# Two expert layers behind a masked attention: x times W_in by seven half-size products on 512-token chunks, with the summed weights streamed from DRAM

## The chip, the core and the metric

The kernel runs on one core of a Trainium2 chip. The time is device microseconds of one execution on that core. Inside the core TensorE (PE) multiplies, VectorE (DVE), ScalarE (ACT) and GpSimd (POOL) work on elements, and the queue on SyncE (SP) issues the DMAs.

## What is computed

Softmax attention with a threshold (4 batches, 8 heads, 576 tokens, head size 64) gives x, 2304 tokens by 512. Two expert layers follow, cut from the reference:

```python
def _moe_ref(x, w_in, w_out):
    h = x @ w_in                       # 2304x512 @ 512x2048
    g = h * np.clip(h + 3.0, 0.0, 6.0) / 6.0
    return (g @ w_out)                 # 2304x2048 @ 2048x512
def _moe2_ref(x, w_in, w_out):
    h = x @ w_in
    g = h - np.tanh(h)
    return (g @ w_out)
x = _moe_ref(x=x, **moe_kwargs)
return _moe2_ref(x=x, **moe2_kwargs)
```

## The kernel before

The attention goes over 16 pairs of heads (`pairs`), nine units each. While it runs, GpSimd splits the weights of the first expert, one block of 128 rows or columns a pair, into a rounded part and a rest (`win_hi`, `win_lo`, `wout_hi`, `wout_lo`), all of which stay in SBUF. Every fp32 product of the expert layers is three matmuls of the reduced type fp32r: hi times hi, hi times lo, lo times hi.

The tokens then run in six chunks of 384 (`CH`) through layer one and again through layer two. In a chunk, a step f stands for 128 of the 2048 hidden columns. `hidden(C, f)` (line 416) is 12 matmuls of 384 columns: four blocks of the inner size 512, three passes each, with the weights as the stationary side. ScalarE applies relu or tanh (lines 685, 688), VectorE forms g (842, 845), ScalarE rounds it to `g_hi` (693), VectorE takes the rest `g_lo` (847), and `contract(C, f, layer)` (line 498) multiplies by W_out: 12 matmuls of 384 columns in layer one (line 518), 9 of 512 columns in layer two (line 521), where g is the stationary side. TensorE issues `hidden(C, f + 2)` ahead of `contract(C, f)`, so each g has one more step's matmuls as cover. Each engine runs its own list in program order and waits on semaphores; nothing reorders the lists, and all DMAs stand in SP's list.

In the last chunk of layer one the second expert's weights are loaded and split in the place of the first's (`load_w2_in`, line 285, and line 292 on SP; lines 705 and 709 on ScalarE; 826 and 831 on VectorE).

Of the kernel before, what the change touches and what calls it, by code (L numbers as in the profile page):

```python
# [5 lines left out]
ALU = mybir.AluOpType  # L28
# [7 lines left out]
X_STEP = 4  # L36

# [21 lines left out]
def program(nc, batches, qT, kT, v, tau, w1_in, w1_out, w2_in, w2_out, out):  # L59
# [19 lines left out]
    CH = 384  # L79
    CHUNKS = TOK // CH  # L80
    TB = CH // P
    OW = HD + 1
    OCOL = PADDED - BANK
    assert UNITS == STEPS and 2 * TAIL == P and TOK % CH == 0 and 2 * HD == P and FB == PAIRS and KB == H // 2
    scale = float(HD) ** -0.5
    assert scale == 0.125

    with ExitStack() as whole:
# [7 lines left out]
        win_hi = keep("win_hi", [P, FB, KB, P], F32R)  # L96
        win_lo = keep("win_lo", [P, FB, KB, P], F32R)
        wout_hi = keep("wout_hi", [P, FB, D], F32R)
        wout_lo = keep("wout_lo", [P, FB, D], F32R)
        xT = keep("xT", [P, KB, TOK])  # L100
        xT_flat = xT[:].rearrange("p k t -> p (k t)")
# [5 lines left out]
        with ExitStack() as stage:  # L107
# [23 lines left out]
            w_raw = sb("w_raw", [P, D])  # L131
            scores = stage.enter_context(nc.psum_tensor("scores", [P, 2, 2, BANK], F32))
            turned = stage.enter_context(nc.psum_tensor("turned", [P, 2, 2 * BANK], F32))
        with ExitStack() as stage:
            def sb2(name, shape, dt=F32):
                return stage.enter_context(nc.sbuf_tensor(name, shape, dt))

            x_hi = sb2("x_hi", [P, KB, CH], F32R)
            x_lo = sb2("x_lo", [P, KB, CH], F32R)
            g = sb2("g", [P, 2, CH])  # L140
            g_hi = sb2("g_hi", [P, 2, CH], F32R)
            g_lo = sb2("g_lo", [P, 2, CH], F32R)
            rows = sb2("rows", [P, TB, D])
            win_raw2 = sb2("win_raw2", [P, 2, KB, P])
# [24 lines left out]
        x_hi_ready, x_lo_ready, x_used = sem("x_hi_ready"), sem("x_lo_ready"), sem("x_used")  # L169
        h_ready, act_ready, g_ready = sem("h_ready"), sem("act_ready"), sem("g_ready")  # L170
        g_hi_ready, g_lo_ready, g_used = sem("g_hi_ready"), sem("g_lo_ready"), sem("g_used")
        y_ready, y_taken = sem("y_ready"), sem("y_taken")
        w2_in_loaded = [sem("w2_in_loaded0"), sem("w2_in_loaded1")]
        w2_out_loaded = [sem("w2_out_loaded0"), sem("w2_out_loaded1")]
        w2_in_hi, w2_out_hi = sem("w2_in_hi"), sem("w2_out_hi")
        w2_in_split, w2_out_split = sem("w2_in_split"), sem("w2_out_split")
        rows_stored = [sem(f"rows_stored{t}") for t in range(TB)]

        def pairs(eng, emit):

            emit(0, 0, True, False)
            with eng.Fori(0, PAIRS // 2 - 1) as t:
                emit(2 * t + 1, 1, False, False)
                emit(2 * t + 2, 0, False, False)
            emit(PAIRS - 1, 1, False, True)

# [37 lines left out]
        def _(sp):  # L224
# [25 lines left out]
            def load_w_in(i):  # L250
                if not (isinstance(i, int) and i == 0):
                    sp.wait_ge(w1_split, 2 * i)
                sp.dma_start(w_raw[:], w1_in[bass.ds(i, 1)].rearrange("o p k c -> (o p) (k c)")
                             ).then_inc(w1_loaded, 16)
# [6 lines left out]
            load_w_in(0)  # L261

            def pair(i, par, first, last):
                if not first:
# [4 lines left out]
                sp.wait_ge(w1_split, 2 * i + 1)  # L269
                sp.dma_start(w_raw[:], w1_out[bass.ds(i * P, P), :]).then_inc(w1_loaded, 16)  # L270
                if not last:
# [3 lines left out]
                    load_w_in(i + 1)  # L275

            pairs(sp, pair)


            sp.wait_ge(x_written, PAIRS)  # L280
            sp.wait_ge(w1_split, 2 * FB)
            def load_w2_in(f):
                if f >= 2:
                    sp.wait_ge(w2_in_split, f - 1)
                sp.dma_start(win_raw2[:, f % 2], w2_in[f]).then_inc(w2_in_loaded[f % 2], 16)

            load_w2_in(0)
            load_w2_in(1)
            for f in range(FB):
                if f >= 2:  # L290
                    sp.wait_ge(w2_out_split, f - 1)
                sp.dma_start(wout_raw2[:, f % 2], w2_out[f * P:(f + 1) * P, :]
                             ).then_inc(w2_out_loaded[f % 2], 16)
                if f + 2 < FB:
                    load_w2_in(f + 2)

            with sp.Fori(0, CHUNKS) as c:
                for t in range(TB):

                    sp.wait_ge(y_taken, KB * CHUNKS + TB * c + t + 1)  # L300
                    sp.dma_start(out[bass.ds(c * CH + t * P, P), :], rows[:, t, :]
                                 ).then_inc(rows_stored[t], 16)
            for t in range(TB):
                sp.wait_ge(rows_stored[t], 16 * CHUNKS)


        @block.gpsimd
        def _(pool):
# [30 lines left out]
            def block_of(t, i):  # L339

                dims = "f c" if len(t.shape) == 3 else "f k c"
                return t[:].rearrange(f"p {dims} -> p ({dims})")[:, bass.ds(i * D, D)]
# [12 lines left out]

            def pair(i, par, first, last):
# [3 lines left out]
                split_w(block_of(win_hi, i), block_of(win_lo, i), 2 * i)  # L360
                if not last:
                    pool.wait_ge(w1_split, 2 * i + 1)
                    q_lo(2 * i + 2, 0)
                    k_lo(2 * i + 2, 0)
                split_w(block_of(wout_hi, i), block_of(wout_lo, i), 2 * i + 1)
# [538 lines left out]
```

## Time and profile before

| | us |
|---|---|
| median of 3 runs (lowest, highest) | 1167.92 (1167.55, 1169.36) |
| the profiled execution, its own time | 1167.71 |
| its span, first to last instruction | 1165.9 |
| TensorE busy in it | 1150.3 |
| VectorE, ScalarE, GpSimd busy | 582.1, 498.2, 225.8 |

The profile and the trace come from that one execution. A busy time is the union of an engine's instructions, and matmul rows overlap each other, since each row holds the matmul's whole way through the array; how often one starts is read from consecutive start times.

### The profile page before, as it was taken

The page shows a single profiled execution, that of the slowest core. Times are in us where ns is not written, and L with a number is a line of the kernel's source. Part 1 is how long each engine was busy: PE and PEld are TensorE (multiplying, and loading weights), DVE is VectorE, ACT ScalarE, POOL GpSimd, SP SyncE. Part 2 cuts the span into 40 slices and gives each one's busy share as a digit, 9 for nine tenths or more (in the row PEclk, how much of TensorE's full clock was granted, in tenths as well). Part 3 has the DMA queues.
Part 4 walks back from the last instruction along what each step waited for, and adds up shares of the span by engine and source line. Part 5 has one row for each costly group of instructions (what it writes and reads, how often), then busy time and mean ns, then how long its engine had stood idle before and what let it go on. Part 6 is the DMA issues. An engine that isn't in the chain of part 4 may idle for free.

```text
span 1165.9 us, 20134 instructions
## 1 busy us (share of the span) xinstructions
PE 1150.3 (99%) x7200; PEld 1102.8 (95%) x7200; DVE 582.1 (50%) x1282; ACT 498.2 (43%) x866; POOL 225.8 (19%) x149
## 2 busy tenths in 40 slices
PE   6999999999999999999999999999999999999998
PEld 6999999999999999999999999999999999999897
DVE  6888988888883232333323236642323233232322
ACT  5777777777773232323223235522323232232321
POOL 4666666766740000000000000000000000000000
PEclk9999999999999999999999999999999999999999
DMA  4333333333310000000000003300000000000000
GB/s 113 92 99 101 98 90 95 96 89 95 105 51 28 1 1 1 1 0 0 0 0 0 0 18 118 118 10 1 28 1 27 0 0 27 0 27 0 28 1 28
DMA packets 29396, 46.20 MB, mean 40 GB/s; under 512 B 6576, under 2 KB 10672, under 8 KB 29360
## 3 DMA queue, kind: packets, MB, share of 16 engines
q1 hardware_dynamic: 29360, 45.71, 13.3%
q8 instruction: 23, 0.38, 0.1%
q14 instruction: 13, 0.11, 0.0%
HBM read 40.98 MB, written 4.72 MB: 39 GB/s over the span
## 4 chain that ended last, share of the span: by engine, by line
PE 95%; DVE 3%; issue 1%; DMA 0%; SPq 0%; ACT 0%; POOL 0%; POOLq 0%; DVEq 0%
PE h_ps L431 35%; PE y_ps L518 17%; PE y_ps L521 17%; PE turned L411 12%; PE turned L380 7%; PE scores L401 7%; DVE probs L749 2%; DVE probs L734 1%; DMA q_raw<-qT_dram 0%; POOL qq L323 0%; SPq L237 0%; ACT qq L599 0%; ACT expo L593 0%; DVE rows L822 0%; SPq L238 0%
## 5 line engine op out<-in xcount | busy, mean ns | idle before, releaser
L431 PE MATMUL h_ps<-x_hi,win_hi 128*128 128x384 f32 x768 | 259.5, 338 | 0.0
L431 PE MATMUL h_ps<-x_hi,win_lo 128*128 128x384 f32 x768 | 259.4, 338 | 0.0
L431 PE MATMUL h_ps<-x_lo,win_hi 128*128 128x384 f32 x768 | 259.1, 337 | 0.0
L847 DVE TENSOR_TENSOR g_lo<-g,g_hi 128x384 fp32r<-128x384 f32 x192 | 107.2, 558 | 284.6 <-ACT g_hi L693 284.6
L693 ACT ACTIVATE g_hi<-g 128x384 fp32r<-128x384 f32 x192 | 101.0, 526 | 297.2 <-PE y_ps L521 149.1
L411 PE MATMUL turned<-v_nat,probsT 128*128 128x65 f32 (+1 forms) x1440 | 177.6, 270 | 0.0
L411 PEld LDWEIGHTS turned<-v_nat,probsT 128*128 128x128 f32 x1440 | 172.1, 192 | 0.0
L431 PEld LDWEIGHTS h_ps<-x_hi,win_hi 128*128 128x128 f32 x768 | 144.2, 188 | 4.2
L431 PEld LDWEIGHTS h_ps<-x_lo,win_hi 128*128 128x128 f32 x768 | 144.2, 188 | 4.2
L749 DVE SCALAR_TENSOR_TENSOR probs<-probs,thresh,expo 128x576 f32<-128x576 f32 x144 | 143.0, 993 | 2.6 <-ACT expo L593 1.0
L431 PEld LDWEIGHTS h_ps<-x_hi,win_lo 128*128 128x128 f32 x768 | 144.1, 188 | 0.0
L593 ACT ACTIVATE expo<-probs,neg_max 128x576 f32<-128x576 f32 x144 | 111.5, 774 | 65.0 <-DVE probs L749 60.5
L734 DVE TENSOR_SCALAR_CACHE_REDUCE probs<-scores,consts 128x576 f32<-128x576 f32 x144 | 117.5, 816 | 37.9 <-PE scores L401 36.8
L518 PE MATMUL y_ps<-g_hi,wout_lo 128*128 128x384 f32 x384 | 129.8, 338 | 0.0
L518 PE MATMUL y_ps<-g_hi,wout_hi 128*128 128x384 f32 x384 | 129.8, 338 | 0.0
L518 PE MATMUL y_ps<-g_lo,wout_hi 128*128 128x384 f32 x384 | 129.8, 338 | 0.0
L845 DVE TENSOR_TENSOR g<-h_ps,g 128x384 f32<-128x384 f32 x96 | 53.4, 557 | 123.9 <-ACT g L688 123.9
L521 PE MATMUL y_ps<-wout_hi,g_lo 128*128 128x512 f32 x288 | 114.1, 396 | 0.0
L521 PE MATMUL y_ps<-wout_lo,g_hi 128*128 128x512 f32 x288 | 113.5, 394 | 0.0
L521 PE MATMUL y_ps<-wout_hi,g_hi 128*128 128x512 f32 x288 | 113.4, 394 | 0.0
L842 DVE SCALAR_TENSOR_TENSOR g<-g,h_ps 128x384 f32<-128x384 f32 x96 | 53.1, 553 | 119.1 <-ACT g L685 119.1
L621 ACT ACTIVATE probsT<-turned 128x640 f32<-128x640 f32 x144 | 100.1, 695 | 24.0 <-PE turned L380 24.0
(59 smaller groups left out, 1493.6 us busy)
## 6 DMA issues: line engine op xcount, KB each, us to landing
k_raw<-kT_dram SPq DMA_DIRECT2D x64, 144.0 KB, 2.8
v_nat<-v_dram SPq DMA_DIRECT2D x32, 162.5 KB, 2.3
q_raw<-qT_dram SPq DMA_DIRECT2D x32, 144.0 KB, 2.8
out_dram<-rows SPq DMA_DIRECT2D x18, 256.0 KB, 2.1
q_raw<-qT_dram SPq DMA_DIRECT2D x32, 128.0 KB, 2.5
w_raw<-w_in_dram SPq DMA_DIRECT2D x16, 256.0 KB, 2.7
w_raw<-w_out_dram SPq DMA_DIRECT2D x16, 256.0 KB, 2.6
win_raw<-w_in_dram SPq DMA_DIRECT2D x16, 256.0 KB, 2.9
```

What stands on the lines that cost most here:

```text
L380: last = pe.transpose(slot[:, j * P:(j + 1) * P], rows_of(j), ident[:])
L401: last = pe.matmul(scores[:, (par + w) % 2, h, 0:HALF], qq[:, at:at + P], kk[:, head, keys], start=(n == 0), stop=(n == len(passes) - 1))
L411: last = pe.matmul(slot[:, BANK + OCOL:BANK + OCOL + width], probsT[:, side, j * P:(j + 1) * P], values(j), start=(j == 0), stop=(j == QB ...
L431: last = pe.matmul(h_ps[:, f % 4, 0:CH], w[:, f, kb, :], x[:, kb, :], start=(kb == 0 and n == 0), stop=(kb == KB - 1 and n == 2))
L518: last = pe.matmul(y_ps[:, b, 0:CH], w[:, f, b * P:(b + 1) * P], gg[:, f % 2, :], start=first, stop=stop)
L521: last = pe.matmul(y_ps[:, b, :], gg[:, f % 2, b * P:(b + 1) * P], w[:, f, :], start=first, stop=stop)
L593: act.activation(expo[:], probs[:, w % 3, 0:SEQ], ACT.Exp, bias=neg_max[:, side:side + 1], scale=-1.0).then_inc(exp_done, 1)
L621: act.activation(probsT[:, side, :], slot[:, 0:PADDED], ACT.Copy).then_inc(probsT_ready, 1)
L693: act.activation(g_hi[:, f % 2, :], g[:, f % 2, :], ACT.Copy).then_inc(g_hi_ready, 1)
L734: dve.tensor_scalar(probs[:, w % 3, 0:SEQ].rearrange("p (a b) -> p a b", a=2), scores[:, side, :, 0:HALF], neg_scale, None, ALU.mult, ALU.min,
L749: dve.scalar_tensor_tensor(p, p, thresh[:, side:side + 1], expo[:], ALU.is_le, ALU.mult).then_inc(masked, 1)
L847: dve.tensor_tensor(g_lo[:, f % 2, :], gs, g_hi[:, f % 2, :].bitcast(F32), ALU.subtract).then_inc(g_lo_ready, 1)
```

## The change

x times W_in is done as one level of Strassen's scheme (Winograd's variant) on chunks of 512 tokens. A group q stands for 256 hidden columns, eight to a chunk (`GROUPS`); the 512 by 256 block of W_in and the 512 by 512 block of x are cut in quarters. Seven products of quarters (`PRODUCTS`) take the place of eight: each is two inner blocks times three passes, six matmuls of 256 columns, so a group is 42. Four full chunks (`FULL`) are done so; the last 256 tokens of a layer go plainly, 24 matmuls of 256 columns a group (`hidden`). VectorE adds the products from PSUM (U2, U3, C22, C21, C12). GpSimd takes the rests of g, which VectorE did.

The split operands of W_in no longer stay in SBUF. In the first chunk of a layer each group's raw block (512 KB) is loaded (`load_block`), VectorE makes four sums of quarters (`sum_block`) and the rest of the sums (`split_sums`), ScalarE rounds four pieces, GpSimd takes three rests; the 14 operands, 1.83 MB, lie in one of three places of `slot`, and `store_slot` writes them and one more quarter (0.26 MB, `a21`) to DRAM. In the later chunks `load_slot` reads 1.83 MB a group back (1.05 MB in the last chunk). x goes through DRAM too (`xs`, `y1`), and is loaded, summed, rounded and split once a chunk. The blocks W_in of the first expert leave the attention; the first x chunk's and the first block's work is put into its last three pairs. The loops over chunks are written out.

The core of the diff:

```diff
+S1, S2, S3, S4, A11, A12, A22, A21 = range(8)
+B11, T2, T3, T1, B21, T4, B22 = range(7)
+PRODUCTS = ((A11, B11, 0), (S2, T2, 1), (S3, T3, 2), (S1, T1, 3), (A12, B21, 0), (A22, T4, 2), (S4, B22, 3))
+U2, U3, C22, C21, C12 = 1, 2, 3, 4, 5
...
+            def load_block(q):
+                layer, _, _, p = place(q)
+                if BLOCK_BASE[q]:
+                    sp.wait_ge(a_lo_done, 4 * BLOCK_BASE[q])
+                src = (w1_in, w2_in)[layer]
+                for n in range(2):
+                    sp.dma_start(w_block[:, 2 * n:2 * n + 2, :].rearrange("p a c -> p (a c)"),
+                                 src[2 * p + n].rearrange("p k c -> p (k c)")).then_inc(block_loaded, 16)
+
+            def store_slot(q):
+                layer, _, _, p = place(q)
+                sp.wait_ge(a_lo_done, 4 * (BLOCK_BASE[q] + 1))
+                sp.dma_start(ws[layer][p][:, :, 7, :], a21[:].bitcast(F32)).then_inc(a21_stored, 16)
+                if BLOCK_BASE[q]:
+                    sp.wait_ge(a_stored, 16 * BLOCK_BASE[q])
+                sp.dma_start(ws[layer][p][:, :, 0:7, :], slot[:, q % 3].bitcast(F32)).then_inc(a_stored, 16)
...
+            for q in range(TOTAL):
+                layer, chunk, c, p = place(q)
...
+                if place(min(q + 2, TOTAL - 1))[2] == 0:
+                    store_slot(q + 2)
+                if place(min(q + 3, TOTAL - 1))[2] == 0:
+                    load_block(q + 3)
...
+            def bank_free(q, k):
+                if k == 4:
+                    pe.wait_ge(c11_copied, COPY_BASE[q] + 1)
+                elif k == 5:
+                    pe.wait_ge(summed, SUM_BASE[q] + U3)
+                elif k == 6:
+                    pe.wait_ge(summed, SUM_BASE[q] + C22)
...
+                elif k == 0:
+                    pe.wait_ge(g_ready, G_BASE[q - 1] + 1)
+                else:
+                    pe.wait_ge(summed, SUM_BASE[q - 1] + (U2, C21, C12)[k - 1])
...
+            def product(q, k):
+                _, chunk, _, p = place(q)
+                a, b, bank = PRODUCTS[k]
+                if k == 0:
+                    group_ready(q)
+                if p == 0:
+                    pe.wait_ge(x_lo_done, X_BASE[chunk] + k + 1)
+                bank_free(q, k)
+                for kb in range(2):
+                    for n, (wp, xp) in enumerate(((0, 0), (0, 1), (1, 0))):
+                        last = pe.matmul(h_ps[:, bank, 0:HALF_T], slot[:, q % 3, wp, a, kb * P:(kb + 1) * P],
+                                         x_ops[:, b, xp, kb * HALF_T:(kb + 1) * HALF_T],
+                                         start=(k < 4 and kb == 0 and n == 0), stop=(kb == 1 and n == 2),
+                                         skip_group_check=True)
                 last.then_inc(h_ready, 1)
...
+            for q in range(1, TOTAL):
+                if is_full(q):
+                    for k in range(4):
+                        product(q, k)
+                    contract(q - 1, 0)
+                    for k in range(4, 7):
+                        product(q, k)
+                    contract(q - 1, 1)
...
+            def round_piece(q, n):
+                hi, src = a_piece(q, 0, n)
+                if n == 0:
+                    act.wait_ge(block_loaded, 32 * (BLOCK_BASE[q] + 1))
...
+                if n == 3:
+                    act.wait_ge(s_summed, 4 * (BLOCK_BASE[q] + 1))
+                act.activation(hi, src, ACT.Copy).then_inc(a_hi_done, 1)
...
+            def sum_block(q):
+                a11, a12, b21, a22 = (w_block[:, k, :] for k in range(4))
+                s1, s2, s3, s4 = (s_sum[:, k, :] for k in range(4))
+                base = 4 * BLOCK_BASE[q]
+                dve.wait_ge(block_loaded, 32 * (BLOCK_BASE[q] + 1))
+                dve.wait_ge(a_lo_done, base)
+                dve.tensor_tensor(s1, b21, a22, ALU.add).then_inc(s_summed, 1)
+                dve.tensor_tensor(s3, a11, b21, ALU.subtract)
+                dve.wait_ge(s_summed, base + 1)
+                dve.tensor_tensor(s2, s1, a11, ALU.subtract).then_inc(s_summed, 2)
+                dve.wait_ge(s_summed, base + 3)
+                dve.tensor_tensor(s4, a12, s2, ALU.subtract).then_inc(s_summed, 1)
+
+            def split_sums(q):
+                hi, src = a_piece(q, 0, 3)
+                lo, _ = a_piece(q, 1, 3)
+                dve.wait_ge(a_hi_done, 4 * (BLOCK_BASE[q] + 1))
+                dve.tensor_tensor(lo, src, hi.bitcast(F32), ALU.subtract).then_inc(a_lo_done, 1)
...
+                    dve.wait_ge(c11_copied, COPY_BASE[q] + 1)
+                    add_product(q, U2, 0, 2, u2[:], c11[:], 1)
+                    add_product(q, U3, U2, 3, u3[:], u2[:], 2)
+                    add_product(q, C22, U3, 4, cs[:, 2, :], u3[:], 3)
+                    if q == 0:
+                        sum_block(1)
+                        split_sums(1)
+                    between(q)
+                    gate(q, 1, 0, slice(0, HALF_T), bank(0))
+                    add_product(q, C21, 0, 6, cs[:, 1, :], u2[:], 2)
+                    add_product(q, C12, 0, 7, cs[:, 0, :], u2[:], 3)
+                    gate(q, 2, 1, slice(0, WIDE), cs[:, 1:3, :].rearrange("p a t -> p (a t)"))
+                    gate(q, 3, 0, slice(HALF_T, WIDE), cs[:, 0, :])
...
+                if q + 2 < TOTAL and place(q + 2)[2] == 0:
+                    split_sums(q + 2)
```

**TensorE, layer one, between two steps or groups.** Before, the end of one step's W_in matmuls and the start of a W_out run; `h_ps` holds x times W_in, `y_ps` the output:

```order
L431 MATMUL h_ps<-x_hi,win_hi 128x384
L431 MATMUL h_ps<-x_lo,win_hi 128x384
L431 MATMUL h_ps<-x_hi,win_lo 128x384
L518 MATMUL y_ps<-g_hi,wout_hi 128x384
L518 MATMUL y_ps<-g_hi,wout_lo 128x384
```

Now, in group 1 and after, three products (18 matmuls) stand between two runs of W_out matmuls:

```order
L730 MATMUL y_ps<-g_hi,wout_hi 128x512
L730 MATMUL y_ps<-g_hi,wout_lo 128x512
L730 MATMUL y_ps<-g_lo,wout_hi 128x512
L683 MATMUL h_ps<-x_ops,slot 128x256 x18
L730 MATMUL y_ps<-g_hi,wout_hi 128x512
L730 MATMUL y_ps<-g_hi,wout_lo 128x512
L730 MATMUL y_ps<-g_lo,wout_hi 128x512
```

The runs became 24 and 18 matmuls of 256 columns between runs of 12 of 512.

**VectorE, the beginning of layer one.** Before, the last of the attention and then the two operations of each step:

```order
L771 TENSOR_SCALAR inv_sum<-o_raw 128x10 [waits o_normed,o_taken]
L774 RECIPROCAL inv_sum<-inv_sum 128x10 [waits sums_ready]
L842 SCALAR_TENSOR_TENSOR g<-g,h_ps 128x384 [waits act_ready]
L847 TENSOR_TENSOR g_lo<-g,g_hi 128x384 [waits g_hi_ready]
L842 SCALAR_TENSOR_TENSOR g<-g,h_ps 128x384 [waits act_ready]
L847 TENSOR_TENSOR g_lo<-g,g_hi 128x384 [waits g_hi_ready]
```

Now, group 1 of the first chunk; `u2`, `u3`, `cs` (printed `u` and `cs`) hold sums of products, `w_block` the raw weights, `s_sum` the sums of weights, `slot` the operands:

```order
L1093 TENSOR_TENSOR u<-h_ps,c 128x256 [waits h_ready,c11_copied]
L1093 TENSOR_TENSOR u<-h_ps,u 128x256 [waits summed,h_ready]
L1093 TENSOR_TENSOR cs<-h_ps,u 128x256 [waits summed,h_ready]
L1124 TENSOR_TENSOR s_sum<-w_block 128x256 [waits a_lo_done,block_loaded]
L1125 TENSOR_TENSOR s_sum<-w_block 128x256
L1127 TENSOR_TENSOR s_sum<-s_sum,w_block 128x256 [waits s_summed]
L1129 TENSOR_TENSOR s_sum<-w_block,s_sum 128x256 [waits s_summed]
L1099 SCALAR_TENSOR_TENSOR g<-g,h_ps 128x256 [waits act_ready]
L1093 TENSOR_TENSOR cs<-h_ps,u 128x256 [waits h_ready] x2
L1099 SCALAR_TENSOR_TENSOR g<-g,cs 128x512 [waits act_ready]
L1099 SCALAR_TENSOR_TENSOR g<-g,cs 128x256 [waits act_ready]
L1135 TENSOR_TENSOR slot<-s_sum,slot 128x1024 [waits a_hi_done]
```

Between the third addition of a group and its first gate (`g<-g,h_ps`) now stand the four sums of weights for the group two later, the first of which waits for `block_loaded`; the rest of these sums stands at the group's end and raises `a_lo_done`.

**SP, after the attention.** Before, the loads of the second expert's weights follow, each issued when its place is free:

```order
L248 DMA v_nat<-v_dram 128x325 [waits o_ready]
L270 DMA w_raw<-w_out_dram 128x512 [waits w1_split]
L285 DMA win_raw<-w_in_dram 128x512 [waits w1_split,x_written]
L285 DMA win_raw<-w_in_dram 128x512
L292 DMA wout_raw<-w_out_dram 128x512
```

Now, the blocks of layer one's first chunk; `w_block<-w1_in_dram` is `load_block`, the two rows with `ws0` are `store_slot`:

```order
L361 DMA xs<-x_stage 128x576 [waits x_written] x2
L384 DMA w_block<-w1_in_dram 128x512 [waits a_lo_done]
L384 DMA w_block<-w1_in_dram 128x512
L390 DMA ws0<-a21 256x1x256 [waits a_lo_done]
L393 DMA ws0<-slot 256x1x1792
L390 DMA ws0<-a21 256x1x256 [waits a_lo_done]
L393 DMA ws0<-slot 256x1x1792 [waits a_stored]
L384 DMA w_block<-w1_in_dram 128x512 [waits a_lo_done]
L384 DMA w_block<-w1_in_dram 128x512
```

Each block's load stands behind the stores of the block before it, and waits, as they do, for that block's `a_lo_done`.

## Rows read from the trace of the kernel before

**Rows 1.** The page: span, and busy time of each engine.
```profile
span 1165.9 us, 20134 instructions
...
PE 1150.3 (99%) x7200; PEld 1102.8 (95%) x7200; DVE 582.1 (50%) x1282; ACT 498.2 (43%) x866; POOL 225.8 (19%) x149
```

**Rows 2.** Busy time by stretch: layer one, layer two, the second expert's weights loading.
```profile
core 0: us, PE busy (x) PEld busy (x) DVE busy (x) ACT busy (x) POOL busy (x), PEclk, DMA share, GB/s
400.00:500.00 100.00, 100.00 (x568) 100.00 (x567) 33.69 (x63) 29.91 (x55) 0.00 (x0) 1.00 0.00 1
900.00:1000.00 100.00, 100.00 (x502) 90.33 (x501) 31.49 (x57) 26.32 (x52) 0.00 (x0) 1.00 0.04 16
704.00:708.00 4.00, 4.00 (x25) 4.00 (x24) 2.21 (x5) 1.99 (x5) 0.00 (x0) 1.00 0.45 135
```

**Rows 3.** Timeline of TensorE, layer one: start, duration, engine, line, operation.
```profile
502.23 0.34 PE L431 MATMUL h_ps<-x_hi,win_hi 128*128 128x384 f32 x1
...
504.17 0.34 PE L431 MATMUL h_ps<-x_hi,win_lo 128*128 128x384 f32 x1
```

**Rows 4.** The same in layer two, matmuls of 512 columns.
```profile
900.15 0.40 PE L521 MATMUL y_ps<-wout_hi,g_hi 128*128 128x512 f32 x1
...
902.02 0.39 PE L521 MATMUL y_ps<-wout_hi,g_lo 128*128 128x512 f32 x1
```

**Rows 5.** The same in the attention, 288 columns and 65.
```profile
200.64 0.29 PE L401 MATMUL scores<-kk_hi,qq 128*128 128x288 f32 x1
200.77 0.29 PE L401 MATMUL scores<-kk_lo,qq 128*128 128x288 f32 x1
...
201.44 1.23 PE L411 MATMUL turned<-v_nat,probsT 128*128 128x65 f32 x10
202.48 0.38 PE L401 MATMUL scores<-kk_hi,qq 128*128 128x288 f32 x1
```

**Rows 6.** Costliest groups by line and shape, TensorE.
```profile
L431 PE MATMUL h_ps<-x_hi,win_hi 128*128 128x384 f32 x768 | 259.5, 338 | 0.0
...
L521 PE MATMUL y_ps<-wout_hi,g_hi 128*128 128x512 f32 x288 | 113.4, 394 | 0.0
```

**Rows 7.** The same for VectorE, ScalarE and GpSimd.
```profile
L693 ACT ACTIVATE g_hi<-g 128x384 fp32r<-128x384 f32 x192 | 101.0, 526 | 297.2 <-PE y_ps L521 149.1 <-PE y_ps L518 143.1 <-DVE g L845 2.6
...
L348 POOL TENSOR_TENSOR wout_lo<-w_raw,wout_hi 128x512 f32 x14 | 22.3, 1595 | 2.3 <-POOL wout_hi L346 2.3
L845 DVE TENSOR_TENSOR g<-h_ps,g 128x384 f32<-128x384 f32 x96 | 53.4, 557 | 123.9 <-ACT g L688 123.9
...
L826 DVE TENSOR_TENSOR win_lo<-win_raw,win_hi 128x512 fp32r<-128x512 f32 x16 | 11.1, 691 | 0.0
...
L709 ACT ACTIVATE wout_hi<-wout_raw 128x512 fp32r<-128x512 f32 x16 | 9.8, 616 | 0.0
```

**Rows 8.** Timeline of VectorE and GpSimd, end of the attention.
```profile
329.86 0.81 DVE L749 SCALAR_TENSOR_TENSOR probs<-probs,thresh,expo 128x576 f32<-128x576 f32 x1
...
334.11 1.25 POOL L336 TENSOR_TENSOR o_raw<-o_raw,inv_sum 128x640 f32<-128x640 f32 x1
...
334.24 1.73 DVE L749 SCALAR_TENSOR_TENSOR probs<-probs,thresh,expo 128x576 f32<-128x576 f32 x1
```

**Rows 9.** The DMA queue on SP: issue time and duration of two issues.
```profile
704.13 0.33 SPq L292 DMA_DIRECT2D wout_raw<-w_out_dram  x1
704.50 0.43 SPq L285 DMA_DIRECT2D win_raw<-w_in_dram  x1
```

**Rows 10.** DMA issues: engine, operation, count, KB each, median us to landing.
```profile
win_raw<-w_in_dram SPq DMA_DIRECT2D x16, 256.0 KB, 2.9
wout_raw<-w_out_dram SPq DMA_DIRECT2D x16, 256.0 KB, 2.7
```

**Rows 11.** Timeline of TensorE shortly after its first instruction.
```profile
8.44 0.44 PE L401 MATMUL scores<-kk_hi,qq 128*128 128x288 f32 x1
8.68 0.44 PE L401 MATMUL scores<-kk_lo,qq 128*128 128x288 f32 x1
```

More of the change, by code:

```diff
@@ new lines, in program @@
+        G_BASE = counted(lambda q: 3 if is_full(q) else 2)
+        COPY_BASE = counted(lambda q: 1 if is_full(q) else 0)
+        BLOCK_BASE = counted(lambda q: 1 if place(q)[2] == 0 else 0)
+        LOAD_BASE = [counted(lambda q, n=n: 1 if place(q)[2] and q % 3 == n else 0) for n in range(3)]
+        X_BASE, T_BASE, XDMA_BASE, YDMA_BASE, Y_BASE = [0], [0], [0], [0], [0]
+        Y_BLOCKS = []
+        for chunk in range(2 * CHUNKS):
+            full, layer = chunk % CHUNKS < FULL, chunk // CHUNKS
+            tokens = WIDE if full else HALF_T
+            X_BASE.append(X_BASE[-1] + (7 if full else 2))
+            T_BASE.append(T_BASE[-1] + (4 if full else 0))
+            Y_BLOCKS.append(KB if layer == 0 else tokens // P)
+            Y_BASE.append(Y_BASE[-1] + Y_BLOCKS[-1])
@@ new lines, in program, with x_loaded_by, quarter, folded @@
+        X_DMAS = [len(x_parts(chunk)) if chunk < CHUNKS else 1 for chunk in range(2 * CHUNKS)]
+        def x_loaded_by(chunk):
+            return 16 * sum(X_DMAS[:chunk + 1])
+        QUARTER = {B11: (0, 0), B21: (1, 0), B22: (1, 1)}
+        def quarter(down, right):
+            return x_raw[:, 2 * down:2 * down + 2, HALF_T * right:HALF_T * (right + 1)]
+        def folded(ap):
+            return ap.rearrange("p (k t) -> p k t", k=2)
+        def t_of(name):
+            return folded(t_sum[:, {T1: 0, T2: 1, T3: 2, T4: 3}[name], :])
@@ new lines, in program, with a_piece, wait_g_free @@
+        A_PIECES = ((slice(4, 6), slice(0, 2)), (slice(6, 7), slice(3, 4)), (None, slice(2, 3)), (slice(0, 4), None))
+        def a_piece(q, part, n):
+            to, block = A_PIECES[n]
+            out = a21[:, part, :] if to is None else slot[:, q % 3, part, to, :]
+            src = s_sum[:] if block is None else (w_block[:, 2, :] if to is None else w_block[:, block, :])
+            return out, src
+        def wait_g_free(eng, q, part):
+            if q < 0:
+                return
+            chunk, p = divmod(q, GROUPS)
+            if (p, part) == (GROUPS - 1, 1):
+                eng.wait_ge(y_ready, Y_BASE[chunk + 1])
+            else:
+                eng.wait_ge(g_used, 15 * chunk + 2 * p + part + 1)
@@ L288, in _ @@
[L288 to L302, printed above, removed]
@@ new lines, in hidden @@
+            def hidden(q, part):
+                _, chunk, _, p = place(q)
+                if part == 0:
+                    group_ready(q)
+                    if p == 0:
+                        pe.wait_ge(x_lo_done, X_BASE[chunk + 1])
+                if p >= 2:
+                    pe.wait_ge(g_ready, G_BASE[q - 2] + part + 1)
+                elif p == 1:
+                    pe.wait_ge(summed, SUM_BASE[q - 2] + (C12 if part == 0 else U2))
+                elif part == 0:
+                    pe.wait_ge(summed, SUM_BASE[q - 1] + C21)
+                else:
+                    pe.wait_ge(g_ready, G_BASE[q - 1] + 1)
+                bank = plain_bank(q, part)
+                passes = [(a, b, kb, wp, xp) for a, b in (((3, 0), (2, 1)) if part == 0 else ((0, 0), (1, 1)))
+                          for kb in range(2) for wp, xp in ((0, 0), (0, 1), (1, 0))]
+                for n, (a, b, kb, wp, xp) in enumerate(passes):
+                    last = pe.matmul(h_ps[:, bank, 0:HALF_T], slot[:, q % 3, wp, a, kb * P:(kb + 1) * P],
+                                     x_ops[:, b, xp, kb * HALF_T:(kb + 1) * HALF_T],
+                                     start=(n == 0), stop=(n == len(passes) - 1))
+                last.then_inc(h_ready, 1)
@@ L567, in chunks @@
[L567 to L581 removed]
+            for k in range(4, 7):
+                product(0, k)
@@ L584, in _ @@
+            for part in range(2):
+                contract(TOTAL - 1, part)
         @block.scalar
```

670 lines of the change are left out of this document (426 added, 244 removed).

## The prediction

> **What bounds the kernel now.** I read the page's first part, then the busy time by stretch, then single starts on TensorE. The page shows a span of 1165.9 us with TensorE busy for 1150.3 [rows 1]; the execution's own time is 1167.71, 0.2 below the median of the runs, so the sum below is made against 1167.7 and needs no correction. By stretch, TensorE is busy all 100 us of 100 in either layer, VectorE some 34 and 31, ScalarE 30 and 26, GpSimd not at all, and the DMAs idle [rows 2]. No engine makes TensorE wait there; a layer is as long as its list of matmuls. The price of one is the distance between starts: 1.94 us over 11 steps, 0.176, for 384 columns [rows 3]; 1.87 over 8, 0.234, for 512 [rows 4]; 0.130 for 288, and 0.104 for ten passes of 65 columns in 1.04 us [rows 5]. The 338 and 394 ns of the groups [rows 6] are a matmul's way through the array, during which the next ones start; they are no price. So above some 0.104 a matmul costs about 0.455 ns a column.
>
> **The matmuls.** x times W_in was 6 chunks x 2 layers x 16 steps x 12 = 2304 matmuls, 2304 x 0.1764 = 406.4 us. Now it is 64 full groups x 42 and 16 plain ones x 24, 3072 of 256 columns. No row has 256. From above it is bounded by the 0.130 of 288 columns, from below by the 0.104 of the short passes; the two slopes between the rows (0.48 and 0.45 ns a column) and 256 x 0.455 all give 0.115 to 0.117, and I take 0.116: 356.4 us, a gain of 50.0 (bounds 7 and 87). One product in eight less for 8/9 of the tokens would be 45; the rest is from where the lines are read. W_out in layer one was 1152 x 0.1764 = 203.2 and is 768 of 512 and 192 of 256 columns, 179.6 + 22.3: a gain of 1.4. In layer two it stays 864 of 512. A full group is then 42 x 0.116 + 24 x 0.234 = 10.5 us, as long as TensorE never waits.
>
> On the price of a matmul the Trainium skill, "TensorE: Matmul & The Clock Gate", section Back-to-back issue gap, says columns over 2.4 GHz plus 2.5 ns, 109 ns for 256. The trace disagrees: it would make 162 of the 176 and 216 of the 234 measured here. By it the estimate of the gain would be some 21 us larger; the measurement decides.
>
> **The chunks after the first.** Per group VectorE has seven operations of 256 columns and one of 512; the line through 557 ns for 384 and 691 for 512 gives 0.42 for 256, 3.6 us in all. ScalarE has three of each, about 0.44 and 0.62, 3.2 us; GpSimd two of 512 at 1.6, 3.2 us [rows 7]. All lie beside 10.5. The latest part of g goes C12 sum 0.42, gate 0.69, rounding 0.62, rest 1.6: 3.4 us with hand-offs under 4, covered by one run of W_out (2.8) and four products (2.8). So nothing; if the cover were 1 us short, it would be that in each of 48 groups. A slot's 1.83 MB is issued about two groups ahead and is priced below at 7 us, so nothing.
>
> **The first chunk of each layer: a loop.** For the block of group q+2, call L the landing of its raw weights and A the moment all its operands are split (`a_lo_done`). VectorE stands at `sum_block(q+2)` until L, in front of group q's own gates. From L to A, in program order: four sums 1.7; ScalarE rounds their 1024 columns, 1.0, and only then starts group q's relu, 0.44; gate 0.42; two sums of products 0.85; the gate of 512 columns 0.69, beside its relu; gate 0.42; the rest of 1024 columns 1.2. That is 6.7, about 7.2 with hand-offs. GpSimd splits pieces and g at the same time, and such overlap is seen to hurt: one form of VectorE operation takes 0.81 us alone and 1.73 beside a GpSimd operation [rows 8]. I add 1 us of the 4 that doubling all such operations would cost: A = L + 8.2 (7.2 to 11).
>
> From A to the next L: SP issues the stores of 0.26 and 1.83 MB and, behind them, the load of 0.52, which could not go earlier since it waits for A too. Two loads of 256 KB issued 0.37 us apart [rows 9] land 2.7 and 2.9 us after their issues [rows 10], so the second needs 0.57 us more, 460 GB/s; by share of busy time it is 135/0.45 = 300 GB/s [rows 2]. Between them, 380: 2.62 MB take 6.9 us, and 2.7 less 0.7 leaves 2.0 fixed, with 0.4 of issue 9.3 (8 to 11). A cycle is 17.5 us (15 to 22) against TensorE's 10.5: 7.0 lost each time. No row of this trace has a load behind a large store; that the load waits for it is my assumption.
>
> On this the Trainium skill, "DMA: Bandwidth & Descriptors", section Queues, rings and completion order, says that each DMA engine takes descriptors in ring order. By it the load waits, and the estimate stands; no run yet shows it here.
>
> Who waits: TensorE's product 0 of group q+1 needs gate 1 of group q, which by the same terms comes at L + 3.6, with its share of the additions L + 4.4. **Layer one:** block 1 is loaded only after the last of x is written, about 8 us after product 0 of group 0; its operands are ready at about 13. Then go the stores of blocks 0 and 1, and block 2 lands at about 22.5. All gates of group 0 stand behind it, and group 1 begins at 26.9, where TensorE would have been free at 5.4: 21.5 lost. Five more blocks are five cycles, 35. **Layer two:** the blocks for groups 40 and 41 are made during plain groups, whose gates stand ahead of the sums; two rounds of the loop, with the second expert's W_out loads in the same queue, put group 41 some 22 late, and five cycles follow, 35. Together 114.
>
> **The rest.** In the last three pairs of the attention GpSimd gets 19 more operations and loses three pairs' share of W_in's splits, and ScalarE gets 11: I take 3 us (0 to 8). The plain groups of layer one, 5.6 us each, wait for W_out loads of the second expert: 4 (0 to 10).
>
> Sum: 1167.7 - 50.0 - 1.4 + 114 + 3 + 4 = 1237.
>
> **Rivals.**
> The load passes the store, and the loop is off the path (the other side). Then a cycle is 8.2 + 3.5 = 11.7, 1.2 over a group, twelve in all; the two beginnings shrink to about 14 and 10. 1167.7 - 51.4 + 36 + 7 = 1159. The change is faster once the first chunks cost less than 44 together, that is, with beginnings of 24, once a cycle is below 12.5 us. For it: transfers are 2.7 us now and share the sixteen engines. Against: one queue, 2.1 MB ahead. If the prediction's doubled operations also fail to appear, 1149.
>
> The clock. At its start, after no work at all, TensorE spaces 288 columns by 0.24 us [rows 11], 1.2 GHz, and later by 0.130, 2.4 GHz; in both layers the granted clock is 1.00 [rows 2]. In the loop TensorE waits some 6 us in one piece per cycle. If each wait returns it to 1.2 GHz for the whole group, a group is about 21 us, over the cycle by 3.5, twelve times: 1280. Against: the loop has slack, since products 4 to 6 are long done at L, so a short slow spell costs nothing. The Trainium skill, "TensorE: Matmul & The Clock Gate", section The HAM clock gate, has idleness bring the half rate back; no row of before shows such a return.
>
> A matmul of 256 columns stays at 0.130, held by its weights: 3072 x 0.014 = 43 more, 1280. Against: the 0.104 of the 65-column passes, each with its own weights.
>
> **How the numbers follow.** The forecast, a binding loop, has 0.70; the load that passes 0.10; the clock 0.10; dear short matmuls 0.06; a cancellation near no change 0.04. The forecast's own range goes by a cycle of 15 to 22 (-25 to +45) and the matmul's 0.113 to 0.120 (-9 to +12), joined 1205 to 1285, and down to 1195 if the beginnings are 10 shorter as well. 1195 to 1285 leaves out the first rival and the far end of the others, about 2 in 10. A change of 0.2%, 2.3 us, is what this kernel's runs can tell from none: faster 0.11, same 0.02, slower 0.87.
>
> **What would show it.** Right: starts 0.116 apart in x times W_in; in both first chunks TensorE busy about 60%, one wait per group released by the gate, and VectorE waiting for a DMA on `w_block`; later chunks full at 10.5 us a group. Wrong: `w_block` landing within 4 us of its issue while the store still runs; starts at 0.130; first chunks with no gaps; or gaps in the later chunks, whose slot loads or GpSimd I hold for covered.

## The result, and the profile after

The changed kernel takes 1392.5 us in the median (1389.6 to 1394.94), the kernel before 1167.86 beside it: 1.192 times as long, with an interval of 1.1891 to 1.1948. The direction was forecast, the size was not: 1237 with a range to 1285. The profiled execution took 1390.88 us; its page begins so (span, busy time of each engine, TensorE's busy tenths and granted clock in 40 slices of 35 us):

```profile
span 1389.1 us, 21375 instructions
...
PE 1203.7 (87%) x7776; PEld 1113.9 (80%) x7776; DVE 666.8 (48%) x1511; ACT 558.2 (40%) x1009; POOL 426.6 (31%) x341
...
PE   7788888788887747779999999994778999999998
...
PEclk9878898888788877889999999996889999999999
```

The two holes around slices 15 and 28 are the first chunks of the layers, as forecast. But the fourteen slices of the attention are at 7 to 8 tenths too, and at a lowered clock; the kernel before keeps TensorE full there. The first matmul of x times W_in started at 352.98 before and starts at 496.31 now (timelines of TensorE, here and below). TensorE's busy tenths in the kernel before, and the first matmul of its experts:

```profile
PE   6999999999999999999999999999999999999998
```
```profile
352.98 0.42 PE L431 MATMUL h_ps<-x_hi,win_hi 128*128 128x384 f32 x1
```

So of the 223 us, **143.3 were lost in the attention**, where I had put 3, and 79.9 behind it (892.8 against 812.9), where my terms come to 66.6. What waited there shows in the waits by engine (us in total, times, longest):

```profile
ACT qq L836 <- DMA q_raw<-qT_dram: 96.0, 17, 10.7
DVE probs L1031 <- ACT expo L830: 87.3, 18, 10.3
...
PE turned L645 <- ACT probsT L858: 80.9, 15, 9.9
```

ScalarE stands 96.0 us, in 17 waits, at the rounding of q, whose transfer has not landed. ScalarE takes its list in order, so the exponentials and the copies of turned probabilities behind it are late, and TensorE behind them. One pair of heads shows why. GpSimd, SP's queue, ScalarE and TensorE, in four timelines of the changed kernel:

```profile
182.03 1.60 POOL L517 TENSOR_TENSOR wout_lo<-w_raw,wout_hi 128x512 f32 x1 [0.17 <-POOL wout_hi L515]
```
```profile
183.83 0.34 SPq L356 DMA_DIRECT2D w_raw<-w_out_dram  x1
184.56 0.51 SPq L340 DMA_DIRECT2D q_raw<-qT_dram  x1
```
```profile
182.57 0.78 ACT L830 ACTIVATE expo<-probs,neg_max 128x576 f32<-128x576 f32 x1 [1.10 <-DVE probs L1031]
189.11 0.68 ACT L836 ACTIVATE qq<-q_raw 128x576 fp32r<-128x576 f32 x1 [5.76 <-DMA q_raw<-qT_dram]
```
```profile
190.44 2.40 PE L645 MATMUL turned<-v_nat,probsT 128*128 128x65 f32 x10 [4.95 <-ACT probsT L858]
...
194.66 1.23 PE L645 MATMUL turned<-v_nat,probsT 128*128 128x65 f32 x10
```

SP may load the next block of W_out only when GpSimd has split this pair's block (`w1_split`), which ends at 183.63, late in the pair. The odd head's q now stands behind that wait in SP's list and starts at 184.56. In the kernel before, the load in front of q waited for an earlier split, and the wait for a late one (`load_w_in`) stood behind q and k. There q was under way 7 us ahead of its use; SP's queue and ScalarE in the kernel before:

```profile
189.77 0.34 SPq L270 DMA_DIRECT2D w_raw<-w_out_dram  x1
192.16 0.48 SPq L237 DMA_DIRECT2D q_raw<-qT_dram  x1
```
```profile
199.38 0.67 ACT L599 ACTIVATE qq<-q_raw 128x576 fp32r<-128x576 f32 x1
```

In the changed kernel TensorE pays twice, with a wait of 4.95 us and with the rate behind it: the ten passes of 65 columns take 2.40 us, and 1.23 a few us later, as in [rows 5]. The stretch rows of TensorE show what it adds up to (stretch, its length, TensorE busy, instructions in brackets, then granted clock, DMA share, GB/s):

```profile
0.00:330.00 330.00, 271.19 (x1936) 0.87 0.24 70
500.00:550.00 50.00, 25.01 (x131) 0.69 0.56 202
640.00:661.00 21.00, 21.00 (x132) 1.00 0.76 268
1110.00:1131.00 21.00, 21.00 (x133) 1.00 0.49 176
```

The last two are two full groups each in later chunks, full and at 1.00, where [rows 2] had the same. In the experts the timeline of TensorE in layer one reads:

```profile
496.31 3.13 PE L683 MATMUL h_ps<-x_ops,slot 128*128 128x256 f32 x24
...
523.54 5.46 PE L683 MATMUL h_ps<-x_ops,slot 128*128 128x256 f32 x24 [21.42 <-DVE g L1099]
531.72 2.32 PE L683 MATMUL h_ps<-x_ops,slot 128*128 128x256 f32 x18
540.42 5.46 PE L683 MATMUL h_ps<-x_ops,slot 128*128 128x256 f32 x24 [3.58 <-DVE g L1099]
```

Group 1 starts 27.2 us after group 0 (forecast 26.9), group 2 another 16.9 later, each released by a gate of VectorE. The transfer they hang on is the row of the DMA issues (KB each, median us to landing); compare [rows 10]:

```profile
w_block<-w_in_dram SPq DMA_DIRECT2D x32, 256.0 KB, 7.3
```

### The profile page after: what moved, and what is told of

Read it like the earlier page. It is cut to its first block, busy times and chain, and to the rows that moved or that the text cites. A ratio compares the mean times of both kernels' runs of the same rounds, so it can differ in the third digit from the quotient of the medians.

```text
span 1389.1 us, 21375 instructions
## 1 busy us (share of the span) xinstructions
PE 1203.7 (87%) x7776; PEld 1113.9 (80%) x7776; DVE 666.8 (48%) x1511; ACT 558.2 (40%) x1009; POOL 426.6 (31%) x341
## 4 chain that ended last, share of the span: by engine, by line
PE 64%; DMA 11%; DVE 8%; issue 5%; POOL 4%; SPq 4%; ACT 3%; ACTq 0%; POOLq 0%; DVEq 0%
PE h_ps L683 19%; PE y_ps L734 12%; PE y_ps L730 12%; PE turned L645 9%; DMA w_block<-w_in_dram 7%; PE scores L635 4%; PE turned L614 4%; DMA q_raw<-qT_dram 3%; PE h_ps L707 3%; POOL wout_lo L517 2%; DVE s_sum L1129 1%; DVE probs L1031 1%; SPq L340 1%; POOL wout_hi L515 1%; DVE slot L1135 1%
## 5 line engine op out<-in xcount | busy, mean ns | idle before, releaser
L683 PEld LDWEIGHTS h_ps<-x_ops,slot 128*128 128x128 f32 x2688 | 362.7, 204 | 93.3 <-POOL a L555 64.8
L683 PE MATMUL h_ps<-x_ops,slot 128*128 128x256 f32 x2688 | 368.4, 296 | 78.0 <-DVE g L1099 42.8
L595 POOL TENSOR_TENSOR g_lo<-g,g_hi 128x512 fp32r<-128x512 f32 (+1 forms) x160 | 193.3, 1230 | 516.1 <-ACT g_hi L936 516.1
L730 PE MATMUL y_ps<-g_hi,wout_hi 128*128 128x512 f32 (+1 forms) x320 | 120.5, 377 | 9.1 <-POOL g_lo L595 9.1
L614 PE MATMUL turned<-ident,probs 128*128 128x128 f32 x720 | 119.4, 301 | 6.1 <-DVE probs L1031 4.6
L730 PE MATMUL y_ps<-g_hi,wout_lo 128*128 128x512 f32 (+1 forms) x320 | 119.9, 375 | 0.0
L730 PE MATMUL y_ps<-g_lo,wout_hi 128*128 128x512 f32 (+1 forms) x320 | 119.5, 373 | 0.0
L635 PE MATMUL scores<-kk_hi,qq 128*128 128x288 f32 x320 | 112.9, 366 | 7.3 <-DVE kk_lo L1060 7.3
L614 PEld LDWEIGHTS turned<-ident,probs 128*128 128x128 f32 x720 | 96.7, 156 | 13.2 <-DVE probs L1031 9.2
L635 PE MATMUL scores<-kk_lo,qq 128*128 128x288 f32 x320 | 99.2, 323 | 0.0
L1093 DVE TENSOR_TENSOR cs<-h_ps,u 128x256 f32<-128x256 f32 x192 | 79.9, 422 | 32.1 <-PE h_ps L683 31.8
```

The source lines that it names most:

```text
L595: pool.tensor_tensor(g_lo[:, q % 2, fi, 0:width], g[:, fi, 0:width], g_hi[:, q % 2, fi, 0:width].bitcast(F32), ALU.subtract).then_inc(g_lo ...
L614: last = pe.transpose(slot[:, j * P:(j + 1) * P], rows_of(j), ident[:])
L635: last = pe.matmul(scores[:, (par + w) % 2, h, 0:HALF], qq[:, at:at + P], kk[:, head, keys], start=(n == 0), stop=(n == len(passes) - 1))
L683: last = pe.matmul(h_ps[:, bank, 0:HALF_T], slot[:, q % 3, wp, a, kb * P:(kb + 1) * P], x_ops[:, b, xp, kb * HALF_T:(kb + 1) * HALF_T], st ...
L730: last = pe.matmul(y_ps[:, b, 0:width], w[:, f, b * P:(b + 1) * P], gg[:, q % 2, fi, 0:width], start=(first and n == 0), stop=(end and n = ...
```

## The experiments

The theory: SP's order costs the attention its time, and in the first chunks the loop from a block's operands over store and load to the next block does. The rivals: the new work in the attention; the bandwidth, or VectorE beside GpSimd, in the first chunks.

**e1_q_first: the load of W_out behind q and k.**

```diff
                 if not last:
                     load_qk(2 * i + 2, 0)
-                    load_w_out(i + 1)
                     load_qk(2 * i + 3, 1)
...
                     store_x(i - 1, 1 - par)
+                if not last:
+                    load_w_out(i + 1)
```

> The changed kernel with one line moved: in each pair of the attention SP loads the next block of W_out after the odd head's q and k, at the end of the pair, not in front of them. Theory (SP's order: q and k of the odd head queue behind a wait for GpSimd's split of W_out, ScalarE stands at q's rounding, and TensorE starves and falls to half clock): nearly all of the attention's 143 us come back; experts start at 353 to 358 as before, ScalarE waits for q_raw under 10 us in all instead of 96, and the total is 1392 - 140 = 1250 (1238 to 1262). Rival (the new work in the attention costs the time: x's pieces and their stores in the last three pairs, the waits on GpSimd, another instruction order on TensorE): the experts still start after 430, and the total stays over 1320.

Measured: 1263.0 us (1.082, 1.0765 to 1.0873), a microsecond over the range. The experts start at 366.3, and ScalarE's wait for q_raw is down to

```profile
ACT qq L837 <- DMA q_raw<-qT_dram: 2.5, 2, 1.9
```

So 130 of the 143.3 us came back with one line; behind the attention nothing changed (894.6 us against 892.8). The 13.3 that remain are not SP's. TensorE's waits there (from 330 to 362) name one of 6 us, and the timelines of GpSimd and TensorE show what stood ahead of k and where the experts start:

```profile
PE scores L636 <- issue: 6.0, 1, 6.0
```
```profile
338.73 1.78 POOL L538 TENSOR_TENSOR x_ops<-x_raw,x_ops 128x512 fp32r<-128x512 f32 x1
...
342.91 1.40 POOL L501 TENSOR_TENSOR kk_lo<-k_raw,kk_hi 128x576 fp32r<-128x576 f32 x1
```
```profile
366.27 3.13 PE L684 MATMUL h_ps<-x_ops,slot 128*128 128x256 f32 x24
```

The last head's k is split only behind four pieces of x; TensorE does nothing from 338.4 to 344.4, where that split ends, and then runs at a granted clock of 0.64 in the slice from 340 to 350. The profile names no engine for this wait ("issue"); that it is k is read from the times, and e5_k_first tests it.

**e2_before_w_first: the kernel before, with such a wait ahead of q.**

```diff
                     load_qk(2 * i + 2, 0)
+                    load_w_in(i + 1)
                     load_qk(2 * i + 3, 1)
...
-                    load_w_in(i + 1)
```

> The kernel before with one line moved: in each pair SP loads the next block of W_in (which waits for GpSimd's split of the W_out block of this pair) ahead of the odd head's q and k, not behind them. No Strassen, no pieces of x, same matmuls. Theory (SP's order alone costs the attention's time): the experts start at 480 to 500 instead of 353, ScalarE waits for q_raw 80 to 100 us in all, granted clock in the attention under 0.9, and the total is 1168 + 130 to 145 = 1300 to 1315. Rival (the wait needs something else of the change to hurt): the experts start by 370 and the total is under 1190.

Measured: 1301.35 us (1.1145, 1.109 to 1.1201). In its profile (span 1311.8, at the upper end of its runs) the experts start at 497.7, and ScalarE waits as in the changed kernel:

```profile
ACT qq L599 <- DMA q_raw<-qT_dram: 85.8, 17, 5.9
```

Behind the attention it takes 814.1 us, like the kernel before. The order of SP's list alone costs 130 us or more, without any of Strassen's work. So the new work is out as the cause of these 130 us.

**e3_load_first: e1, with the load of a block ahead of the store.** In the loop over the groups, and alike for block 2 ahead of the loop:

```diff
-                if place(min(q + 2, TOTAL - 1))[2] == 0:
-                    store_slot(q + 2)
                 if place(min(q + 3, TOTAL - 1))[2] == 0:
                     load_block(q + 3)
+                if place(min(q + 2, TOTAL - 1))[2] == 0:
+                    store_slot(q + 2)
```

> The kernel of e1_q_first, and in SP's list the load of the next raw W_in block is issued ahead of the store of the finished block instead of behind it, in both first chunks; the same bytes and matmuls. Theory (the load waits behind 2.1 MB in the queue): w_block lands 3 to 4 us after its issue instead of 7.3, a cycle of the first chunk falls from 17.3 to 12 to 13, twelve of them and the beginnings give 55 to 70 us, total 1180 to 1195. Rival (the sixteen engines share the bytes in whatever order, or the slot's store and its load back become the bound in place of the raw load): the cycle stays above 16 and the total is within 10 us of e1_q_first.

Measured: 1187.94 us (1.0174, 1.0122 to 1.0226), 75 less than e1_q_first, where 55 to 70 were expected. Landing times and TensorE's starts in the first chunk:

```profile
w_block<-w_in_dram SPq DMA_DIRECT2D x32, 256.0 KB, 2.9
```
```profile
389.19 4.83 PE L684 MATMUL h_ps<-x_ops,slot 128*128 128x256 f32 x24 [15.57 <-DVE g L1100]
...
401.62 3.04 PE L684 MATMUL h_ps<-x_ops,slot 128*128 128x256 f32 x24
...
412.48 3.04 PE L684 MATMUL h_ps<-x_ops,slot 128*128 128x256 f32 x24
```

The load lands in 2.9 us instead of 7.3, and group 2 follows group 1 after 12.4 us and group 3 after 10.9, where e1_q_first has 16.9 and 18.3. The load did wait behind the store: without that wait the cycle comes close to the 10.6 of a group's own matmuls (42 x 0.1195 + 24 x 0.234). The sixteen engines move the same bytes in either order, so the rival of bandwidth is out. The Trainium skill's rule in "DMA: Bandwidth & Descriptors", section Queues, rings and completion order, that an engine takes descriptors in ring order, agrees with these landings.

**e4_two_blocks: e1, with two buffers for raw blocks.**

```diff
+            w_block1 = sb2("w_block1", [P, 4, HALF_T])
...
+        def raw(q):
+            return (w_block, w_block1)[BLOCK_BASE[q] % 2]
...
+                if q + 4 < TOTAL and place(q + 4)[2] == 0 and BLOCK_BASE[q + 4] > 3:
+                    load_block(q + 4)
```

> The kernel of e1_q_first with a second buffer for the raw W_in block, so that a load is issued a whole group earlier and no longer waits until the block before it is split; sums, stores and matmuls as before. Theory (the loop from the split of a block to the landing of the next one is what holds the first chunks): with it cut, cycles in the first chunk come down to the work of a group, 10.5 to 12 us, and the total to 1168 - 50 + 10 to 40 = 1130 to 1160, under the kernel before. Rival (2.6 MB of stores and loads in a group, or VectorE beside GpSimd, hold a cycle by themselves): cycles stay at 14 to 17 and the total is over 1195.

Measured: 1182.93 us (1.0128, 1.0077 to 1.0179), between the totals of theory and rival. Behind the attention 816.8 us, against 819.0 in e3_load_first: loading earlier brings little more than loading first. The load also stands ahead of the store in this kernel, so the second buffer was not tried without that order. From 393.7 on the sums of the next blocks start 11.0, 10.7, 11.1 and 10.7 us apart, the time of a group; what stayed was the two beginnings. TensorE:

```profile
387.84 5.46 PE L693 MATMUL h_ps<-x_ops,slot 128*128 128x256 f32 x24 [15.69 <-DVE g L1109]
```

Group 1 starts 21.5 us after group 0: group 0's gates still stand behind the sums and roundings of blocks 1 and 2, and those wait for transfers in their turn. In the timelines VectorE waits 4.8 us for the load of block 1, and ScalarE 2.7 and 4.7 us at its rounding of a21 (blocks 1 and 2), for the store of the a21 before.

**e5_k_first: e1, with k ahead of x's pieces on GpSimd.** In the last two pairs:

```diff
                     normalize(i - 1, 1 - par)
+                if last:
+                    for n in range(3, 7):
+                        split_x(n)
...
-                if isinstance(i, int) and i == PAIRS - 2:
-                    pool.wait_ge(q_ready, 2 * i + 4)
-                    for n in range(3, 7):
-                        split_x(n)
```

> The kernel of e1_q_first, in which GpSimd splits the last four pieces of x behind the last head's k and the last but one normalization, not in front of them; nothing else. In e1_q_first TensorE waits 6 us at 338 for that k, then runs at half clock, and the experts start at 366 instead of 353. Theory (this one place of GpSimd's list is all that is left of the attention's loss): the experts start at 352 to 356 and the total is 1263 - 11 to 14 = 1250 (1247 to 1254). Rival (the sums and splits of x in the two pairs before, or the operands of the first group that GpSimd now makes later, cost as much): start after 361, total over 1258.

Measured: 1257.27 us (1.0774, 1.0726 to 1.0821); the experts start at 359.6. The 6 us wait is gone, and half of the 13 with it; the claim that this place was all of it is wrong. In the last 30 us of the attention no wait of TensorE is above 2 us; the longest is the first product, for a block operand of GpSimd, whose list is now full to the end:

```profile
359.57 4.55 PE L683 MATMUL h_ps<-x_ops,slot 128*128 128x256 f32 x24 [1.71 <-POOL slot L556]
```

**e6_best: all of it together.** e4_two_blocks with e5's order, and

```diff
+            a21b = sb2("a21b", [P, 2, HALF_T], F32R)
...
+                if last:
+                    sp.wait_ge(q_ready, 2 * PAIRS)
+                    sp.wait_ge(k_ready, 2 * PAIRS)
+                    load_block(1)
...
-            store_x(PAIRS - 1, 1)
-            load_block(1)
             load_block(2)
             store_slot(0)
+            store_x(PAIRS - 1, 1)
```

> The kernel of e4_two_blocks with GpSimd's order of e5_k_first, two buffers for the piece a21, the second raw block loaded during the last pair and summed before the first gates, the store of block 0 ahead of that of x, and in the plain groups GpSimd's rests of g ahead of the next block's pieces. Theory (the first chunks lost only by waits, so that the matmuls saved come through when the waits are gone): experts start at 353 to 356, the beginning of layer one loses under 6 us instead of some 28, that of layer two 10 to 16, total 1183 - 12 - 20 - 4 = 1147 (1138 to 1156), 1 to 2.5% under the kernel before. Rival (the wait for one thing is replaced by the next: VectorE beside GpSimd, or stores ahead of loads): total 1165 to 1180, no better than before.

Measured: 1170.41 us (1.002, 0.9998 to 1.0042): no better than before, as the rival had it. Group 1 still starts 13.0 us after group 0, though TensorE is free after 7.3, and in the worst 50 us of layer two's beginning TensorE is busy 33.8 (34.5 in e4_two_blocks). The chain that ended last names the reason at both places: VectorE's sums and splits for the next block, in layer two x's and W_out's as well, ahead of the gates. At group 1 of layer one, the chain and TensorE's timeline:

```profile
366.00 0.42 DVE s_sum L1144
366.43 0.06 DVE s_sum L1145
366.49 1.26 issue
367.75 0.95 DVE s_sum L1147
368.72 0.84 DVE s_sum L1149
369.58 1.06 ACT slot L930
370.67 0.48 ACT g L948
371.17 0.43 DVE g L1119
```
```profile
371.74 5.07 PE L702 MATMUL h_ps<-x_ops,slot 128*128 128x256 f32 x24 [5.66 <-DVE g L1119]
```

Four sums, counted 1.7 us in the prediction, take 3.6 here, and the gate that TensorE waits for is last. (The second sum runs 1.48 us from 366.34 in VectorE's timeline; the chain shows it as 0.06 and the 1.26 of "issue".)

**e7_gates_first: gates ahead of blocks.** On VectorE, and alike on ScalarE and GpSimd:

```diff
                     gate(q, 2, 1, slice(0, WIDE), cs[:, 1:3, :].rearrange("p a t -> p (a t)"))
                     gate(q, 3, 0, slice(HALF_T, WIDE), cs[:, 0, :])
+                    blocks_between(q)
```

`blocks_between` holds the work for the next blocks, which stood in `between`, ahead of the gates. Further, x's pieces stand at most two in a row in GpSimd's list, from the pair PAIRS - 4 on, layer two's x operands 2 to 6 are made at layer one's plain group 5, and the later half of the second expert's W_out is split at groups 42 to 45.

> The kernel of e6_best with the work on the next blocks moved again: in the first chunks the sums, roundings and rests of block q+2 stand behind group q's gates on VectorE, ScalarE and GpSimd, not in front of them; x's pieces for layer one are made two at a time over the last four pairs of the attention, not in the last three; for layer two, x's sums and five of seven operands are made two groups earlier, and the second half of the second expert's W_out is split four groups later. Same matmuls, same bytes. Theory (what e6_best still loses, about 13 us at the beginning of layer one, 20 at that of layer two and 6 in the attention, is only work that stands in front of a gate): experts start at 353 to 355, group 1 within 7 us of group 0, the two beginnings lose under 12 us together, total 1170 - 22 to 30 = 1145 (1138 to 1152). Rival (VectorE beside GpSimd is full in those stretches, and the work waits wherever it stands): total 1162 to 1172, within 1% of e6_best.

Measured: **1157.08 us, 0.9901 of the kernel before (0.9872 to 0.993)**: faster than both kernels, but short of the 1138 to 1152 expected. The profiled execution took 1159.55. Group 1 follows group 0 after 7.9 us:

```profile
359.68 3.12 PE L716 MATMUL h_ps<-x_ops,slot 128*128 128x256 f32 x24
...
367.59 3.11 PE L716 MATMUL h_ps<-x_ops,slot 128*128 128x256 f32 x24 [0.34 <-DVE g L1140]
```

By stretch (TensorE, its weight loads, VectorE, ScalarE, GpSimd; clock, DMA share, GB/s) the two beginnings read, first in e6_best and then in e7_gates_first:

```profile
360.00:450.00 90.00, 83.63 (x504) 75.02 (x504) 68.26 (x107) 41.27 (x80) 44.20 (x36) 0.95 0.74 280
755.00:845.00 90.00, 74.59 (x451) 66.78 (x452) 73.01 (x112) 41.83 (x88) 42.90 (x35) 0.94 0.69 256
```
```profile
360.00:450.00 90.00, 85.89 (x540) 76.63 (x539) 71.73 (x115) 43.69 (x84) 49.61 (x38) 1.00 0.78 296
755.00:845.00 90.00, 79.52 (x481) 70.19 (x480) 69.36 (x109) 41.77 (x83) 40.41 (x32) 0.96 0.70 258
```

In TensorE's instructions, 540 against 504 and 481 against 451 in the same 90 us. VectorE is busy 68 to 73 of 90 us there (in e1_q_first, 16 to 24 of 50 in the stretches of later chunks), so part of the rival may hold too. TensorE's longest sum of waits in the whole run is for VectorE's additions of products:

```profile
PE h_ps L716 <- DVE u L1134: 9.8, 7, 1.5
```

That VectorE bounds the beginnings now is not shown. The attention, which was to end at 353 to 355, ends at 359.7 as in e5_k_first. Of the 6.7 us against the kernel before, 3.9 are lost before x's first piece (the fifth head's q is rounded at 43.77, there at 39.87). In e6_best, whose list for the first heads is the same, that q is at 40.24, so the 3.9 may belong to this one execution; what makes them stays open.

## Why the prediction was wrong

**The step that failed is in "The rest".** It priced the attention by the operations added in its last three pairs, 3 us (0 to 8), and held the other thirteen for unchanged. They were not: the change takes W_in's loads out of SP's list, and the load of W_out that stands ahead of the odd head's q now waits for the late split of this pair's block, a wait that used to stand behind q and k. What is queued behind that wait was not followed. It cost 130 us (e1_q_first gives them back, e2_before_w_first makes them without the change). Counting operations shows nothing here: the attention loses loads and splits by the change. What is left with q first is 13.3, also outside the 0 to 8, and all but 0.5 of it comes in the last three pairs (the 27th head's q is rounded at 275.00 in e1_q_first, at 274.55 before). 6.0 is one wait for k behind x's pieces; e5_k_first took 6.7 off. Of the rest, 6.6, some 2.5 go between the q of the 30th and the 31st head (13.6 us apart in e1_q_first and e5_k_first, 11.2 before, 11.9 in e7_gates_first with x's pieces spread), and 1.7 is the wait for the block operand; the other part is open.

**The price of a matmul** was right in kind and 3% low: 24 of 256 columns fill 2.86 to 2.88 us, 0.1195 each, not 0.116 (both within 0.113 to 0.120). 3072 x 0.1195 = 367.1, a gain of 39.3, not 50.0. The rival with 0.130 is out. The prediction's "21 us larger", by the rule of the Trainium skill, "TensorE: Matmul & The Clock Gate", section Back-to-back issue gap (given there for an isolated matmul), sets the rule's 109 ns against the measured 0.1764 us of 384 columns. With the rule's 109 and 162 on both sides the gain is 38.4, an estimate, close to the 39.3: the measured 0.1195 and 0.1764 are both some 9% above the rule.

**The later chunks at nothing** was right: two groups take 21.2 to 21.3 us, TensorE full.

**The loop** was right term by term. From the landing at 535.87 to the split 7.7 us (forecast 8.2), from the split before to that landing 9.2, and from this split to the next landing 10.4 (forecast 9.3), the first gate 4.4 behind the landing (4.4), cycles 16.9 to 18.1 (17.5), the start of group 1 27.2 (26.9). With the measured price the time from the experts' start is 812.9 - 39.3 - 1.4 + 114 + 4 = 890.2; the trace has 892.8. With that price and 13.3 for the attention the whole sum is 1258.3; e1_q_first, without the 130, takes 1263.0. The assumption that the load waits behind the store is shown by e3_load_first. That it "could not go earlier" holds for its wait, but not for its place in the list. The range's lower end is 5 us too wide for its two terms, -25 and -9, which join to 27 and give 1210.

**The rivals.** "The load passes the store" did not happen, but was priced well: its terms, at the measured 0.1195 and from the experts' start on, are 812.9 - 40.7 + 36 + 4 = 812.2, and e3_load_first, where the load goes first, has 819.0. "The clock returns to 1.2 GHz" did happen, without its price. After the waits of the loop 24 matmuls take up to 5.46 us, which is 0.23 each, twice the 0.1195, at a granted clock of 0.69 from 500 to 550. But the rate does not last for the group (its next 18 matmuls take 2.32 us, as they do in the later chunks), and the group still ends inside the cycle (3.58 us of waiting are left), as the argument against it said. In the attention, where nothing has slack, such returns add to the waits. Up to the experts TensorE is busy 402.0 of 496.3 us in the changed kernel, at a granted clock of 0.86, and 347.0 of 366.3 in e1_q_first, at 0.99, in 2875 matmuls each. So of the 130 us some 75 are idle time and 55 the rate behind the waits. The Trainium skill, "TensorE: Matmul & The Clock Gate", section The HAM clock gate, has idleness bring the half rate back, and here the trace agrees: 2.40 against 1.23 us for the same ten passes.

## What to carry to other kernels

When a change adds or moves a transfer, read the list of the engine that issues it as one reads a compute engine's: which wait stands ahead of it, when that wait ends in the trace, and what is queued behind, all through the program and not only where the new work is. A saving in matmuls comes through only if what prepares their operands stands behind the work that TensorE waits for; here one load ahead of a store was worth 75 us, and gates ahead of sums, with the other moves of the last kernel, 13. Price each order by the rows, since the work that was added was the same in the slowest kernel and in the fastest.

## What the runs showed of the hardware

A load of 256 KB lands 2.9 us after its issue with the stores behind it, and 7.3 with 2.1 MB of stores ahead of it in the same queue (medians of e3_load_first and the changed kernel). VectorE's sum of two 256-column tiles takes 0.42 us, and 1.37 in the median for the last of a block's four, which runs while GpSimd splits; in e7_gates_first two of the four are at 1.52 and 1.40. [Rows 8] had shown the same for another form. In the loop the 1 us that the prediction added for it was enough (7.7 against 8.2); where four sums stand in front of a gate it doubles them, 1.7 to 3.6.
